# A weight remainder between the first and the second transfer of a gather, and two digit sums one step later

**Trace summary.** How to read it: one execution, slowest core, us unless ns; L and a number is a source line. 1 busy time by engine, 2 the same in 40 slices (tenths; PEclk the granted TensorE clock), 3 DMA queues, 4 the chain that set the end, 5 groups by cost and what they waited for, 6 DMA issues and landing times. The chain is left out here.

```text
span 889.5 us, 21102 instructions
## 1 busy us (share of the span) xinstructions
PE 827.9 (93%) x7658; PEld 748.8 (84%) x7658; DVE 519.0 (58%) x1424; ACT 407.8 (46%) x1006; POOL 322.0 (36%) x331
## 2 busy tenths in 40 slices
PE   6789999999999999999999999759999999999995
PEld 5677888888888888888998989658898898898995
DVE  4768856756765665564434343477675675766620
ACT  4565545445544544454444444204445454354461
POOL 5662112202211221130000000018677776786782
PEclk9999999999999999999999999859999999999998
DMA  9975421331323213201101000033652633615511
GB/s 197 252 196 146 121 72 36 93 79 41 63 80 87 67 40 78 66 1 38 49 1 48 0 24 1 24 103 119 212 203 68 215 130 120 233 33 210 198 55 45
DMA packets 99301, 85.49 MB, mean 96 GB/s; under 512 B 63664, under 2 KB 71856, under 8 KB 99248
## 3 DMA queue, kind: packets, MB, share of 16 engines
q1 hardware_dynamic: 93808, 74.74, 29.2%
q0 software_dynamic: 3072, 9.44, 3.8%
q10 hardware_dynamic: 2368, 0.59, 0.4%
HBM read 70.60 MB, written 14.16 MB: 95 GB/s over the span
## 5 line engine op out<-in xcount | busy, mean ns | idle before, releaser
L520 PE MATMUL PS<-xs,W 128*128 128x256 f32 x1728 | 234.7, 286 | 1.3 <-DVE xT L430 1.3
L520 PEld LDWEIGHTS PS<-xs,W 128*128 128x128 f32 x1728 | 223.2, 190 | 12.5 <-issue 3.5
L520 PE MATMUL PS<-W,g 128*128 128x512 f32 x864 | 224.1, 396 | 6.3 <-DVE g L663 5.5
L520 PEld LDWEIGHTS PS<-W,g 128*128 128x128 f32 x864 | 152.3, 188 | 38.4 <-DVE g L663 10.0
L627 ACT ACTIVATE scratch<-PS,minus 128x256 f32<-128x256 f32 x144 | 68.3, 474 | 217.9 <-DVE scratch L654 217.9
L654 DVE TENSOR_SCALAR scratch<-PS 128x256 f32<-128x256 f32 x144 | 61.0, 424 | 115.9 <-PE PS L520 115.5
L439 POOL TENSOR_TENSOR P<-P,top 128x640 f32<-128x640 f32 x11 | 13.9, 1262 | 239.6 <-DVE top L389 239.6
L1532 POOL TENSOR_TENSOR w1s<-w1r,w1s 128x512 fp32r<-128x512 f32 x64 | 81.0, 1284 | 39.1 <-ACT w1s L1421 38.9
L1328 PE MATMUL PS<-ehs,w2s 128*128 128x288 f32 x256 | 81.0, 316 | 0.0
L1328 PE MATMUL PS<-exs,w1s 128*128 128x288 f32 x256 | 80.5, 315 | 0.3 <-DVE exs L1479 0.3
L663 DVE TENSOR_TENSOR g<-g_sb,g 128x256 fp32r<-128x256 f32 x144 | 77.8, 540 | 0.1
(11 more groups left out here) (198 smaller groups left out, 1434.1 us busy)
## 6 DMA issues: line engine op xcount, KB each, us to landing
w1r<-in_moe_w SPq DMA_DIRECT2D x16, 1024.0 KB, 5.1
w2r<-in_moe_w SPq DMA_DIRECT2D x16, 1024.0 KB
vd<-in_v SPq DMA_DIRECT2D x16, 288.0 KB
xt<-xT SPq DMA_DIRECT2D x16, 288.0 KB, 2.2
y<-scratch SPq DMA_DIRECT2D x18, 256.0 KB, 2.1
vw<-in_v SPq DMA_DIRECT2D x34, 128.0 KB, 2.8
scratch<-in_moe_w_in SPq DMA_DIRECT2D x8, 512.0 KB, 5.9
scratch<-in_moe_w_out SPq DMA_DIRECT2D x8, 512.0 KB, 4.8
```

What stands on the lines that cost most here:

```text
L520: r = pe.matmul(psum, wsel(w[i]), xsel(x[j]), start=first and t == 0, stop=last and t == 2)
```

**Timings so far.**

- median of 3 runs: 891.99 us (890.39 to 892.27)
- the profiled execution: 891.21 us
- its span: 889.5 us
- TensorE busy: 827.9 us, 93%
- VectorE busy: 519.0 us, 58%
- ScalarE busy: 407.8 us, 46%
- GpSimd busy: 322.0 us, 36%
- mean granted clock: 0.974
- DMA: 85.49 MB, 96 GB/s

**Computes.**

```python
def _moe2_ref(x, w_gate, w1, w2):
    N, D = x.shape                  # 2304, 512
    E = w_gate.shape[1]             # 8
    cap = N // E                    # 288
    logits = x @ w_gate
    flat = logits.flatten()
    order = np.argsort(-flat)
    assigned = -np.ones(N, dtype=np.int64)
    counts = np.zeros(E, dtype=np.int64)
    for idx in order:
        tok, e = (int(idx) // E, int(idx) % E)
        if assigned[tok] >= 0 or counts[e] >= cap:
            continue
        assigned[tok] = e
        counts[e] += 1
        if (assigned >= 0).all():
            break
    out = np.zeros((N, D), dtype=np.float32)
    for e in range(E):
        mask = assigned == e
        h = np.maximum(x[mask] @ w1[e], 0.0)    # w1[e]: 512 x 1024
        out[mask] = h @ w2[e]                   # w2[e]: 1024 x 512
    return out
```

**Patch.** GpSimd's issues of a gather are split. The first transfer is issued ahead of the second weight remainder (f = 1), as before; the other two now follow it, ahead of the third (f = 2). The waits of a gather stay with the first transfer. The sum of the second digit moves from step 57 to 58, the count of the third from 60 to 61 and its sum from 62 to 63. In the first round, which has its own lists, the third to fifth digits' counts and sums each come one step later; the sixth stays.

```diff
--- before.py
+++ after.py
@@ -1305,10 +1305,10 @@
 
         STEPS1, STEPS2 = EFC * KC, KC * EFC
 
-        COUNT = [49, 55, 60, 3, 10, 18]
-        SUM = [51, 57, 62, 5, 13, 19]
-        COUNT_FIRST = [0, 0, 3, 8, 13, 20]
-        SUM_FIRST = [0, 0, 4, 9, 14, 21]
+        COUNT = [49, 55, 61, 3, 10, 18]
+        SUM = [51, 58, 63, 5, 13, 19]
+        COUNT_FIRST = [0, 0, 4, 9, 14, 20]
+        SUM_FIRST = [0, 0, 5, 10, 15, 21]
         RANK, LIST = 28, 40
         TURN_X = [59, 59, 62, 62]
         TURN_X_LAST = [61, 61, 62, 62]
@@ -1515,13 +1515,14 @@
             pool.tensor_scalar(coord[:, :, :, 0], first_cmask[:, :, :], part_no[:, 0:1], None, ALU.mult).then_inc(coords, 1)
             pool.tensor_tensor(coord[:, :, :, 1], first_cmask[:, :, :], wide(tile_no[:, :], GT), ALU.mult).then_inc(coords, 1)
 
-        def gather(pool, r):
-            pool.wait_ge(gidx_ready, r + 1)
-            if not isinstance(r, int) or r > 0:
+        def gather(pool, r, tiles=range(GT)):
+            if 0 in tiles:
+                pool.wait_ge(gidx_ready, r + 1)
+            if 0 in tiles and (not isinstance(r, int) or r > 0):
                 pool.sem_inc(turns_pool, 1)
                 pool.wait_ge(x_turned, KC * r)
                 pool.sem_inc(turns_pool, 1)
-            for c in range(GT):
+            for c in tiles:
                 pool.indirect_dma_start(out=xg[:, c, :], out_offset=None, in_=y_dram[:, :],
                                         in_offset=bass.IndirectOffsetOnAxis(ap=gidx[:, c:c + 1].bitcast(U32), axis=0)).then_inc(
                                             first_gathered[c] if isinstance(r, int) and r == 0 else gathered, 16)
@@ -1569,7 +1570,9 @@
                     pool.tensor_copy(sidx[:, :], gidx[:, :]).then_inc(sidx_ready, 1)
             for f in range(EFC):
                 if f == 1:
-                    gather(pool, r + 1)
+                    gather(pool, r + 1, [0])
+                if f == 2:
+                    gather(pool, r + 1, [1, 2])
                 pool_w1(pool, r + 1, f)
 
         w1_v = w1.rearrange("e (k p) f -> e p k f", p=128)
```

**Estimate beforehand.** The prediction took TensorE to bound the expert rounds. It summed -2.2 (rounds), -0.6 (VectorE collisions) and +1.4 us (last gather) to -1.4 us, and forecast 890.8 us, range 888.4 to 893.4.

**Outcome.** New time over old: 0.9907, so faster.

The changed kernel took 883.62 us (median of 20 runs, 878.13 to 889.67) against 891.65 us before (20 runs, 885.48 to 894.22): 8.0 us less, ratio 0.9907 with a 95% interval of 0.989 to 0.9924. The forecast of 890.8 us, with a range down to 888.4 us, is missed: the kernel gained 8.0 us where the forecast had 1.2 us (891.99 to 890.8).

The account below looks back on a forecast made before the run.

Parts of the forecast that it names:

- What removes the wait: Sum at step 51, rounds 0 to 5: a weight remainder after the first issue breaks the hold; the 1.69 us wait goes.
- What the later issue costs: Turning of the gathered rows: second and third issues end about 1.2 us later, so TensorE waits about 1.4 us there.
- the 3.7 us: Median landing of a gather transfer, counted from the end of its issue; puts the third transfer's data at 673.3.
- The last gather: Gather with no sums beside it, where TensorE already waits 0.43 us: the later issue is paid in full, 1.2 to 1.4 us.
- The small terms: Later sums cost nothing and give room for a held count; fewer VectorE collisions may add 0.1 us a round.
- The 0.6 us from fewer collisions on VectorE: Round's end: residuals of the third and fourth block come ahead of the third digit, perhaps 0.1 us a round.
- The term of -2.2 us for six rounds: Of the 1.69 us wait only 0.3 to 0.4 us are left as gain per round, about 2.2 us in six.

**Why the prediction was wrong.**

The main cause of the outcome is the split of the gather's three issues. With the split alone and the counts and sums at their old steps the kernel took 881.69 us against 890.75 us (ratio 0.9908); with the counts and sums moved alone it took 891.98 us (ratio 1.0011); the whole change has a ratio of 0.9907. What the split takes away is a wait of TensorE of 1.53 to 1.69 us at one sum in each of six rounds, which is zero after the change.

**What removes the wait: right.** The prediction said that three issues in a row on GpSimd hold the signal of TensorE's count, that a weight remainder after the first one lets it through, and that the wait of 1.69 us at the sum of step 51 goes in six rounds. In the changed kernel's trace that wait is zero in all six rounds, and TensorE's waits at sums fall from 10.0 to 1.6 us behind 640 us. Three runs tie this to the unbroken row of issues. With the remainder after the second issue the signals arrive 0.6 to 0.8 us after that issue's end, and the gain stays (884.96 against 890.75 us). With the remainder ahead of all three issues, which then start at the same moment of the round as before, the gain is gone (889.94 us). With a memset of 0.13 us between the first two issues nothing changes (895.12 against 895.28 us).

**What the later issue costs: wrong, and this is the step that failed.** The prediction let the landing follow the third issue: 1.2 us later, 3.7 us behind its end, at 673.3 us of the trace before. TensorE would be there at 672.04, so it was said to wait about 1.4 us at the turning of the gathered rows in each of six rounds and keep only 0.3 to 0.4 us of 1.69 (673.3 - 672.04 is 1.26 us; this slip is small beside the miss). In the changed kernel there is no such wait in the five later rounds, and 0.41 us in the first. The turning starts 3.2 to 3.3 us after the start of the third issue without waiting. Put into the prediction's own sum, 3.2 us from the start of an issue near 668.7 gives 671.9, just ahead of TensorE. Two things were wrong with the 3.7 us:

- It was counted from the end of the issue. The view that it is from counts from the issue's start: the two transfers behind it were issued at 599.00 and 600.23 and landed at 603.09 and 603.49, after 4.1 and 3.3 us, and 3.7 is their mean. Both belong to the first gather, ahead of the rounds in question.
- How long a landing takes depends on how far the weights' load still runs, which the prediction left out. The time from the start of the third issue to the end of the last packet of the load, and of the gathered rows, from the packet records of the traces; where TensorE waits for the rows, it starts 0.5 us after the latter:

| gather | before: load, rows, us | changed: load, rows, us | load held back: rows, us |
|---|---|---|---|
| second | 3.4, 4.7 | 1.4, 3.5 | 2.8 |
| third | 1.8, 4.0 | 0.5, 2.7 | 3.0 |
| fourth | 0.6, 2.7 | -0.2, 2.7 | 2.7 |
| fifth | 0.7, 2.7 | 0.0, 2.7 | 2.7 |
| sixth | 1.2, 3.5 | -0.5, 2.8 | 2.7 |
| seventh | 0.8, 2.8 | -0.4, 2.7 | 2.7 |
| eighth (last) | 2.6, 4.6 | 1.3, 3.4 | 2.7 |

Where the load ends within 0.8 us of the third issue, the rows are in after 2.7 to 2.8 us, as with the load held back; where it runs on for 1.2 us or more they take 3.4 us or more. The later third issue falls behind the load or further towards its end, so in four of the seven gathers its landing got shorter by 0.7 to 1.3 us and made up for the later start in whole or in part. In the other three, where it was short before, the rows are in some 1.1 us later in the round, and TensorE still did not wait. The views by the microsecond show both kinds. Before, third issue at 667.49 (into 401 GB/s) and at 702.91:

```profile
667.00:668.00 1.00, 0.79 (x6) 0.56 (x5) 0.00 (x0) 0.00 (x0) 0.69 (x2) 1.00 1.08 401
...
671.00:672.00 1.00, 1.00 (x25) 0.93 (x23) 0.15 (x1) 0.41 (x1) 1.00 (x2) 1.00 0.03 12
...
705.00:706.00 1.00, 1.00 (x9) 1.00 (x9) 0.83 (x3) 1.00 (x3) 0.24 (x2) 1.00 0.26 98
706.00:707.00 1.00, 1.00 (x22) 0.93 (x21) 0.34 (x1) 0.54 (x2) 1.00 (x1) 1.00 0.00 0
```

After the change, third issue at 673.50, where the load is ending:

```profile
673.00:674.00 1.00, 1.00 (x10) 1.00 (x9) 0.88 (x2) 0.47 (x1) 0.69 (x2) 1.00 0.37 74
...
676.00:677.00 1.00, 1.00 (x11) 0.86 (x9) 0.54 (x3) 0.78 (x2) 1.00 (x2) 1.00 0.01 4
```

The Trainium skill, "DMA: Bandwidth & Descriptors", section "Issuing engines are not separate DMA queues", says that transfers of all issuing engines run on the same 16 DMA engines and interleave. By that rule a transfer issued into the load shares its time, and the trace agrees: 5.15 us from the third issue to the data at the last gather before, 3.2 us with the load out of the way. The Trainium skill, "Perfetto Trace Analysis", section "DMA Instruction — SWDGE (GPSIMD)", says that the end of such an instruction is the end of its descriptors and not of the data; here the instruction is 0.92 us long, and with the load held back the data is in 3.3 us behind its start.

**The last gather: wrong for the same reason.** The gather that no search runs beside was to pay 1.2 to 1.4 us; TensorE waited 0.30 us for its data instead of 0.43 us.

**The small terms.** The prediction said that placing the sums one step later costs nothing. That holds within the noise (ratios 0.9907 with it and 0.9908 without), but it also gives nothing: the sum at step 57 comes in time at its old place, and the rounds between two gathers that no wait for data disturbs are 33.5 to 33.6 us with the old lists and 33.7 to 33.9 us with the new ones. The 0.6 us from fewer collisions on VectorE was not measured by itself, and nothing here shows it.

**The sum.** The prediction's terms were -2.2, -0.6 and +1.4 us. They add up to -1.4 us, which from 891.99 gives 890.6 and not quite the 890.8 that was forecast. The term of -2.2 us for six rounds, the removed wait less the new one at the turning, is the one that was mis-sized: from gather to gather five of them are shorter by 1.6 us each, one of these net of the slow stretch told next, and the first by 0.9 us, 8.8 us together. Another thing was in no term: of the 10.1 us between the first and the eighth gather (235.1 against 245.2 us), 1.4 us are the round before in which TensorE's granted clock fell to 0.50 right behind the wait. That 10.1 is also six times 1.69 us is therefore in part chance; the medians differ by 8.0 us. The landing does vary. With the split alone one round waited 1.87 us for data, 5.25 us after the third issue, and with two issues ahead of the remainder the last gather waited 2.78 us; in both the load ran on for 3.7 and 5.2 us after the third issue. But these are one gather in seven in two of the three traces with a split.

**What stays open:** how a row of indirect issues holds TensorE's signals. The weight traffic is not needed for it: with the load held back until the gather was in, the wait at the sum was still 1.53 us in one of six rounds. In the other five it was 0.3 us with 0.8 us more at the next count, so that the load may still bear on which signal is held; the same split of the wait is seen with the load running, when the remainder stands ahead of all three issues. Why the count's signal comes out after the second issue in some rounds and only after the third in others, at the same distance between first issue and count, is open too; with the counts and sums moved alone both occur in one run. And whether a break has to take time, or has to be another kind of instruction than a memset, was not separated. Also open is why the kernel with the load held back was 5.7 us faster than the one before.

**What to carry to other kernels.**

When two engines that wait for a third start in the same instant although its work was done long before, look at what a fourth engine issues then: here three indirect transfers in a row on GpSimd cost TensorE 1.7 us in each of six rounds, and one 1.3 us instruction of work due anyway, put between them, gave it back. A wait of that length can cost more than itself: look at the granted clock behind it. Before charging a later issue with a later landing, see from which moment a view counts the landing and which transfers it covers, and look at the DMA traffic at both moments, since a transfer that is issued behind a load instead of into it may land as early.

**What the runs showed of the hardware that was not expected.**

- Signals of TensorE reach VectorE and ScalarE late while GpSimd issues indirect transfers, and come out in a burst: comparison and copy start 0.13 us apart, 1.8 and 1.9 us after the start of the third issue (before: 669.27 and 669.40 after 667.49). The count had ended near 666.6, and TensorE ran on with the products until 667.8, when it needed the sum. Behind the burst its signals were quick: the sum started at 669.48 and its result was used at 669.70.
- A row of two issues released them 0.6 to 0.8 us after its end, a row of three 0.9 to 1.0 us (669.27 and 669.40 after 668.41). A memset of 0.13 us between two issues did not break the row, a weight remainder of 1.3 us did.
- The hold needs no other DMA traffic: with 0 GB/s until the gather's own data moved it lasted until 1.90 us after the start of the third issue.
- TensorE's granted clock fell from 1.00 to 0.50 (its level of 1.2 GHz) in or right behind five of the seventeen long waits of TensorE (1.53 to 2.78 us) that the eight traces have from the second gather on: once before, twice with the memset, once with moved counts and sums, and once in the wait of 2.78 us. The first four made a round 1.3 to 1.9 us longer.
